# Attention PV matmuls issued head by head instead of both heads together

### What does this kernel compute?

```python
def _attn_ref(q, k, v, n_sink, window):      # q, k, v: (2, 8, 768, 64) f32; n_sink 4, window 128
    scores = scale * np.matmul(q, k.transpose(0, 1, 3, 2))
    keep = is_sink | in_window
    scores = np.where(keep, scores, -1000000000.0)
    scores = scores - np.max(scores, axis=-1, keepdims=True)
    a = np.exp(scores)
    a = a / (np.sum(a, axis=-1, keepdims=True) + 1e-09)
    return np.matmul(a, v).astype(np.float32)
...
    x = _moe_ref(x=x, **moe_kwargs)          # h = x @ w_in; solu; layer norm; @ w_out
    return _moe2_ref(x=x, **moe2_kwargs)     # 8 experts: relu(x @ w1[e]) @ w2[e], gated
```

### What does the change do?

`pv(p, g)`, which did group g of both heads with their matmuls alternating, becomes `pv(p, m)`, which does group g = m % 3 of head m // 3. Each call now waits for its own copy into `pT` alone. The six calls of a pair stand after steps 7, 8, 10 and 11 of its own body and steps 0 and 1 of the next (before: 8, 10 and 0), and are spread likewise through the part for the last pair. The matmuls, their operands and their start flags are the same; their order differs.

```diff
--- before.py
+++ after.py
@@ -443,38 +443,36 @@
                                         sinks[:, t - 2, :], ident[:, :])
                 last.then_inc(sinkT_full, 1)
 
-            def pv(p, g):
-
-                for m in (g, g + 3):
-                    if m in PT_ON_ACT:
-                        n = len(PT_ON_ACT)
-                        pe.wait_ge(pT_act, n * p + (n + PT_ON_ACT.index(m) + 1))
-                    else:
-                        n = len(PT_ON_DVE)
-                        pe.wait_ge(pT_dve, n * p + (n + PT_ON_DVE.index(m) + 1))
-                if g == 0:
-                    pe.wait_ge(v_loaded[0], 16 * p + 16)
-                    pe.wait_ge(v_loaded[1], 16 * p + 16)
+            def pv(p, m):
+
+                h, n0, n1 = t_group(m)
+                if m in PT_ON_ACT:
+                    n = len(PT_ON_ACT)
+                    pe.wait_ge(pT_act, n * p + (n + PT_ON_ACT.index(m) + 1))
+                else:
+                    n = len(PT_ON_DVE)
+                    pe.wait_ge(pT_dve, n * p + (n + PT_ON_DVE.index(m) + 1))
+                if m % 3 == 0:
+                    pe.wait_ge(v_loaded[h], 16 * p + 16)
+                if m == 0:
                     pe.wait_ge(x_out, p + 1)
-                n0, n1 = t_group(g)[1:]
+                rows_h = slice(64 * h, 64 * h + 64)
                 for j in range(n0 // 2, (n1 + 1) // 2):
+                    vj = v_sb[:, h, j * DH:(j + 1) * DH]
 
                     spans = [(j, min(j + 2, QT))]
                     if j == 1:
                         spans = [(1, 2), (2, 3)]
                     for t0, t1 in spans:
+                        if t0 < 2:
+                            o = bank(X_BANK)[rows_h, t0 * P:t1 * P]
+                        else:
+                            o = bank(X_BANK + 1)[rows_h, (t0 - 2) * P:(t1 - 2) * P]
                         n = 2 * j + (t0 - j)
-                        for h in range(2):
-                            rows_h = slice(64 * h, 64 * h + 64)
-                            if t0 < 2:
-                                o = bank(X_BANK)[rows_h, t0 * P:t1 * P]
-                            else:
-                                o = bank(X_BANK + 1)[rows_h, (t0 - 2) * P:(t1 - 2) * P]
-                            last = pe.matmul(o, v_sb[:, h, j * DH:(j + 1) * DH],
-                                             pT[:, h, n * P:(n + t1 - t0) * P],
-                                             start=(j, t0) in ((0, 0), (1, 2)), stop=False,
-                                             skip_group_check=True)
-                if g == 2:
+                        last = pe.matmul(o, vj, pT[:, h, n * P:(n + t1 - t0) * P],
+                                         start=(j, t0) in ((0, 0), (1, 2)), stop=False,
+                                         skip_group_check=True)
+                if m == 2:
                     last.then_inc(va_used, 1)
 
             def pv_sinks(p):
@@ -521,11 +519,12 @@
             def end_of_pair(p, k):
 
                 if k == 0:
-                    pv(p, 2)
+                    pv(p, 4)
                 if k == 1:
+                    pv(p, 5)
                     pv_sinks(p)
 
-            PV_AFTER = {8: 0, 10: 1}
+            PV_AFTER = {7: 0, 8: 1, 10: 2, 11: 3}
 
             def body(i, before):
                 for k in range(STEPS):
@@ -551,16 +550,19 @@
             end_of_pair(last_pair - 1, 1)
             h1_half(0, 0)
             turn(last_pair, 2)
+            pv(last_pair, 0)
+            pv(last_pair, 1)
             turn(last_pair, 3)
             turn_sinks(last_pair)
             h1_half(0, 1)
+            pv(last_pair, 2)
             turn(last_pair, 4)
-            pv(last_pair, 0)
             h1_half(1, 0)
+            pv(last_pair, 3)
             turn(last_pair, 5)
-            pv(last_pair, 1)
             h1_half(1, 1)
-            pv(last_pair, 2)
+            pv(last_pair, 4)
+            pv(last_pair, 5)
             pv_sinks(last_pair)
```

### What does the profiler show before the change?

One profiled execution on the slowest core, in us unless ns is written; L12 is line 12 of the kernel. 1 busy time (PEld: TensorE's weight loads), 2 busy tenths in 40 slices (PEclk: granted clock), 3 DMA queues, 4 the chain that ended last, 5 costly groups with the idle time before them and its releaser, 6 DMA issues.

```text
span 1380.6 us, 16251 instructions
## 1 busy us (share of the span) xinstructions
PE 1338.7 (97%) x6103; PEld 1087.6 (79%) x6103; DVE 498.0 (36%) x964; ACT 259.2 (19%) x555; POOL 319.9 (23%) x179
## 2 busy tenths in 40 slices
PE   5888999998999999999999999999999999999999
PEld 5666788876788888888888888888888888888887
DVE  6888553426322222222222222222222222222222
ACT  5655443411010202010101010111101010101020
POOL 6555121332011222221111111111111111111110
PEclk9888999999999999999999999999999999999999
DMA  5443100001000000000111000000000000000002
GB/s 165 145 145 99 58 0 1 1 31 61 0 31 30 30 30 30 30 30 30 40 41 41 30 30 30 30 30 30 30 30 30 30 30 30 30 30 30 30 0 92
DMA packets 15988, 56.94 MB, mean 41 GB/s; under 512 B 2144, under 2 KB 4192, under 8 KB 11872
## 3 DMA queue, kind: packets, MB, share of 16 engines
q1 hardware_dynamic: 14848, 55.28, 11.2%
q10 hardware_dynamic: 1120, 1.39, 0.3%
HBM read 53.51 MB, written 3.15 MB: 41 GB/s over the span
## 4 chain that ended last, share of the span: by engine, by line
PE 94%; DVE 3%; issue 1%; ACT 0%; DVEq 0%; ACTq 0%
PE ps L495 29%; PE ps L494 29%; PE ps L496 29%; PE ps L435 2%; PE ps L473 1%; PE ps L406 1%; DVE probs L928 1%; DVE probs L905 1%; PE ps L407 1%; PE ps L575 1%; PE ps L483 1%; PE ps L442 0%; PE ps L411 0%; DVE gate L1127 0%; PE ps L611 0%
## 5 line engine op out<-in xcount | busy, mean ns | idle before, releaser
L495 PE MATMUL ps<-w_unit,h_hi 128*128 128x512 f32 x768 | 306.4, 399 | 0.0
L494 PE MATMUL ps<-w_unit,h_hi 128*128 128x512 f32 x768 | 302.7, 394 | 0.0
L496 PE MATMUL ps<-w_unit,h_lo 128*128 128x512 f32 x768 | 301.0, 392 | 0.0
L883 ACT ACTIVATE h_hi<-ps 128x512 fp32r<-128x512 f32 x192 | 115.2, 600 | 922.9 <-PE ps L496 922.9
L495 PE MATMUL ps<-x_lo,w_unit 128*128 128x512 f32 x720 | 280.4, 389 | 0.0
L494 PE MATMUL ps<-x_hi,w_unit 128*128 128x512 f32 x720 | 280.4, 389 | 0.0
L496 PE MATMUL ps<-x_hi,w_unit 128*128 128x512 f32 x720 | 280.2, 389 | 0.0
L1181 DVE SCALAR_TENSOR_TENSOR acc<-ps,gate_now,acc 128x512 f32<-128x512 f32 x192 | 144.2, 751 | 370.8 <-PE ps L496 370.8
L1106 DVE SCALAR_TENSOR_TENSOR h_lo<-ps,h_hi 128x512 fp32r<-128x512 f32 x192 | 132.8, 692 | 385.8 <-ACT h_hi L883 385.8
L372 POOL TENSOR_SCALAR w_unit<-w_raw 128x2048 fp32r<-128x2048 f32 x31 | 59.3, 1912 | 828.6 <-PE ps L496 823.4
L494 PEld LDWEIGHTS ps<-w_unit,h_hi 128*128 128x128 f32 x768 | 144.2, 188 | 37.5
(11 more groups left out here) (129 smaller groups left out, 1126.7 us busy)
## 6 DMA issues: line engine op xcount, KB each, us to landing
w_raw<-w_exp SPq DMA_DIRECT2D x32, 1024.0 KB, 4.8
q_raw<-qT SPq DMA_DIRECT2D x16, 384.0 KB, 4.2
k_raw<-kT SPq DMA_DIRECT2D x16, 384.0 KB, 4.2
out<-acc SPq DMA_DIRECT2D x12, 256.0 KB, 2.0
w_raw<-w_in SPq DMA_DIRECT2D x8, 256.0 KB, 2.7
w_raw<-w_out SPq DMA_DIRECT2D x8, 256.0 KB, 3.0
v_sb<-v SPq DMA_DIRECT2D x9, 192.0 KB, 2.4
v_sb<-v ACTq DMA_DIRECT2D x7, 192.0 KB, 3.0
```

What stands on the lines that cost most here:

```text
L494: pe.matmul(o, ws[0], xs[0], start=first, stop=False)
L495: pe.matmul(o, ws[0], xs[1], start=False, stop=False)
L496: return pe.matmul(o, ws[1], xs[0], start=False, stop=last)
L883: act.activation(h_hi[:, g, :], bank(g % 4), ACT.Relu).then_inc(h_hi_out, 1)
```

### How long did it take before?

| | before |
|---|---|
| median of 3 runs | 1382.49 us |
| the profiled execution: own time, span | 1382.49 us, 1380.6 us |
| TensorE matmul busy | 1338.7 us (97%) |
| VectorE / ScalarE / GpSimd busy | 498.0 / 259.2 / 319.9 us |
| mean granted TensorE clock | 0.985 |
| 45 to 70 us: TensorE / VectorE busy, granted clock | 20.54 / 21.28 of 25 us, 0.73 |
| TensorE's waits, 20 to 225 us: for VectorE's probs, for VectorE's a_stat, for ScalarE's pT | 9.8 us (8 times), 8.6 us (7), 3.5 us (7) |

### What was predicted before the run?

A loop body was taken as a TensorE stretch then a VectorE stretch, the last pair as TensorE-bound. 10 us in the loop plus 2.7 and 1.0 us made about +13, less 2 for clock: 1393.5 us, range 1386 to 1401.

### What happened to the run time?

Run time went up by 0.86%.

The changed kernel takes 1394.06 us, the median of 4 runs (1392.83 to 1396.14), against 1382.61 us: 1.0086 of before, 95% interval 1.0068 to 1.0103, or about 11.9 us more. It is slower, as forecast (1393.5 us).

The account below looks back on a forecast made before the run.

Parts of the forecast that it names:

- The loss per pair: PV matmuls of each pair: losing the overlap of output halves costs TensorE 2.7 us more, 5.7 against about 3.0 us.
- What of it shows in the loop: Seven bodies: 1.9 us between the wait at 65.70 and the next first scores, less 0.50 us wait: 1.4 us each, 10 us.
- the calls at steps 0 and 1: Start of the next body: the rest of a pair's 2.7 us was to hide in waits for VectorE.
- one wait of 0.50 us: Middle of a body: TensorE's wait for a pT copy, taken off the 1.9 us added there.
- The last pair: TensorE busy 24.82 of 25 us: its 2.7 us and 1.0 us from pair 6 count in full, less little for earlier starts.
- a better clock: TensorE's granted clock: a partly better one was to take 2 us off the sum of +13 us.
- my sum of 11 us: Whole kernel: +13 us from the loop and the last pair, with 2 us taken off for the clock.
- The rival: Gaps before the low clock close, returning 1.7 us per body, ending at 1381 us; chances: faster 0.05, within 0.2% 0.07.

### Why was the prediction right?

**The main cause.** The kernel became slower because PV matmuls of the two heads, with outputs in partitions 0 to 63 and 64 to 127, had run beside each other on TensorE, and no longer do. In the changed kernel four records of 256 columns take 1.08 us, where eight took 1.08 us. The clearest pair of runs: six calls a pair with the heads alternating took 1.0006 of the time before (0.9990 to 1.0022), and with the same places in the loop, but head by head, 1.0094 (1.0070 to 1.0119), of which about 2.6 us belong to the last pair, measured by itself. Leaving order and places as they were and sending both heads into one half took 1395.02 us, 1.0096 of the time before, with nothing of the reordering in it; there eight records take 1.94 us in place of 1.08.

**The loss per pair.** I forecast 2.7 us, from 3.0 to 5.7 us. At the full clock the calls of a pair take 5.6 us after and 2.8 us before, each from its start to the start of the next instruction (6.04 and 3.04 us by the lengths of their rows), 2.8 us more. With one half for the last pair alone the kernel took 2.6 us longer (1.4 to 4.0). Right.

**What of it shows in the loop.** I forecast 1.4 us in each of seven bodies, 10 us. From the first to the seventh group of sink transposes the traces show 107.1 us before and 114.2 us after, 1.2 us for each of six bodies. The run with both heads in one half gives 1.5 us a pair. Right in size, though the reason held only in part. I had the calls at steps 0 and 1 hide in waits for VectorE, and they do: TensorE's waits for VectorE's a_stat, 8.6 us in 7 places before, are gone. But I had one wait of 0.50 us shrink in the middle of the body. In its place a wait of 2.21 us for VectorE's probabilities appeared there in four of the seven bodies; TensorE's waits between 20 and 240 us fell from 22.1 to 20.6 us in all. In the trace VectorE is late because its normalising multiplies, 0.34 us elsewhere, took 0.94 and 1.63 us beside GpSimd's splitting of the next q, each ending 0.14 to 0.16 us after GpSimd's instruction. That GpSimd holds them up is read from this coincidence and was not tested.

**The last pair.** I forecast 3.7 us, 2.7 of its own and 1.0 from the pair before. The stretch from the seventh sink transposes to the last sink matmul also holds the end of the seventh body, with 1.4 us more by my account: 5.1 us together. The traces show 27.2 us before and 30.7 us after, 3.5 us. So I had 1.6 us too much here. The better clock, of which my account gave this stretch no part, worked here too: 0.92 was granted before and 1.00 after.

**The clock, and luck in the sum.** I took off 2 us for a better clock, with no working behind the size, and that is far too little. From the first sink transposes to the last sink matmul, all PV calls together took 24.9 us before and 48.1 us after, 23.2 us more (forecast 21.6). TensorE's idle time took up 3.5 us of that, 19.4 us before and 15.9 us after, where my sum let some 8 us hide in waits. TensorE's other work took 9.2 us less, at a granted clock of 0.93 in place of 0.86 over this stretch. The stretch grew by 10.5 us, and my sum of 11 us meets it because these errors cancel. These are figures of one execution of each kernel, and the clock differs between executions; with both heads in one half, where it hardly moved (0.87 against 0.86), the same stretch grew by 13.0 us. So the mechanism was right, and that the forecast came within 1 us of 1394.06 us is partly luck. The changed kernel's profiled execution also reached its first sink transposes 2.2 us earlier, at 28.51 in place of 30.68 us; TensorE's program is the same up to there, so that is not the change's doing.

The rival said that a better clock would return 1.7 us in every body and end at 1381 us. Its condition came true more than I had thought: the stretch after the wait, granted 0.50 before (64 to 68 us), is granted 1.00 in the same body. But bodies at 1.00 throughout still took 18.2 and 18.6 us. The step of the rival that fails is that TensorE's time at the low clock is all on the path: VectorE is busy 16 us of such a body, and a new wait of 2.21 us for it stands in both. The two bodies that ran part of this stretch at the low clock lack that wait (0.32 us and nothing) and took 17.9 and 17.3 us. That a TensorE which is ahead meets a VectorE that is not is my reading of the timelines, not a result of a run.

**Places.** I gave the earlier and finer calls no price. Moving the first two calls of the changed kernel from steps 7 and 8 to 8 and 9 left it at 1394.01 us, against 1394.06 us, and cutting PV in six alternating calls, none earlier than before, cost nothing clear of noise (1.0006). An alternating call after step 7 did cost: 1.0113, with 6.8 us of new waits for V and for the copy into pT, but fewer waits in all (18.3 against 22.1 us) and a clock of 0.71 in place of 0.85 between 20 and 145 us. That cost is not the changed kernel's, which has none of these waits and a clock of 0.92 there.

**What stays open.** With half the PV columns and the changed order the kernel was no faster (1.0119), at a granted clock of 0.962 to 0.975 over the span instead of the changed kernel's 0.985 to 0.994; moving its early calls did not help (1.0146). Its bodies were 16.6 to 17.3 us long where the clock was granted 0.86 or more and 21.6 to 22.4 us where it was 0.65 to 0.68. Why less work met more of the 1.2 GHz level was not settled. Nor was it settled what sets the clock in the other runs. It was higher with the change, 0.985 to 0.994 over the span against 0.980 to 0.991 in all runs of the kernel before; by what way was not tested. The nearest to the cost at an equal clock is the run with both heads in one half, 1.0096 at 0.84 against 0.85.

### What carries over to other kernels?

When a matmul fills only half of the output partitions, count what its neighbour does: two in different halves run together here, and a reordering that groups them by half doubles their time without adding an operation. To find it in a profile, compare columns per microsecond with a matmul that fills all partitions, as 2048 against 1024 columns in 1.1 us. An experiment that takes work away from TensorE must be read together with the granted clock, or it acquits the true cause.

### What did the runs show of the hardware?

Neighbours in different halves start together: in the first PV call of the kernel before, the twelve records start in pairs 6 to 7 ns apart, in the next call 7 to 36 ns. The Trainium skill, "TensorE: Matmul & The Clock Gate", Part 3, states that matmuls too small to fill the array can run concurrently, each in its own tile of it, and that the partition where the output starts sets the tile's column; the trace agrees, with 1.08 us for eight records that alternate between the halves as for four in one half.

They need not be neighbours in the program. With all of head 0 ahead of head 1 within a call, the second call, of four records a head, still took 1.09 us, with starts in pairs 13 to 14 ns apart. In the first call the program has, for each head, two records of 256 columns and then four of 128. The starts of the records in that call, from the trace, are:

```
start us   33.228 33.709 34.136 34.142 34.316 34.426 34.458 34.535 34.674 34.783 34.892 35.001
columns       256    256    128    256    128    128    256    128    128    128    128    128
```

The 256-column record at 34.142 can only be head 1's first, the seventh in the program, and it starts 6 ns after the third and before three records of head 0. The same page of the Trainium skill states, under "What overlaps and what doesn't", that matmuls start strictly in program order; here the measurement differs, across the two halves, for at least this distance. So most of the overlap is kept, and this order took 1386.14 us, 1.0037 of the time before. How far ahead TensorE takes such a matmul was not tested.
